# Two matmul layers behind a packed attention: plain fp32 products in 128x32 column tiles in place of three products of split operands

**Trace summary.** How to read it: one execution, slowest core, us unless ns; L and a number is a source line. 1 busy time by engine, 2 the same in 40 slices (tenths; PEclk the granted TensorE clock), 3 DMA queues, 4 the chain that set the end, 5 groups by cost and what they waited for, 6 DMA issues and landing times.

```text
span 1503.5 us, 23109 instructions
## 1 busy us (share of the span) xinstructions
PE 1482.1 (99%) x9764; PEld 1287.5 (86%) x9764; DVE 515.1 (34%) x942; ACT 559.0 (37%) x1105; POOL 47.6 (3%) x42
## 2 busy tenths in 40 slices
PE   6999999999999999999999999999999999999999
PEld 3889899999999999999888888888888888888887
DVE  5543343425344343545222222222222222222222
ACT  4655463545546354555222222222212222222222
POOL 0000000000000000001010000101010010101000
PEclk9999999999999999999999999999999999999999
DMA  7834344343433421234101010000101000010000
GB/s 253 290 115 135 116 126 124 126 105 132 113 138 109 141 101 48 82 106 141 58 0 57 0 56 0 29 29 0 57 0 56 1 29 29 0 57 0 28 1 29
DMA packets 94136, 113.44 MB, mean 75 GB/s; under 512 B 32848, under 2 KB 54096, under 8 KB 94032
## 3 DMA queue, kind: packets, MB, share of 16 engines
q1 hardware_dynamic: 94032, 111.96, 23.0%
HBM read 89.52 MB, written 22.41 MB: 74 GB/s over the span
## 4 chain that ended last, share of the span: by engine, by line
PE 97%; DVE 1%; ACT 1%; DMA 1%; issue 0%; SPq 0%; ACTq 0%
PE h_ps L558 9%; PE h_ps L560 9%; PE y_ps L574 9%; PE y_ps L572 9%; PE h_ps L559 9%; PE y_ps L573 9%; PE y_ps L539 9%; PE y_ps L538 9%; PE y_ps L537 9%; PE h_ps L520 5%; PE h_ps L522 4%; PE h_ps L521 4%; PE at_ps L449 2%; PE at_ps L407 1%; PE at_ps L429 1%; PE at_ps L385 1%
## 5 line engine op out<-in xcount | busy, mean ns | idle before, releaser
L682 ACT ACTIVATE t_h<-h_ps 128x512 f32<-128x512 f32 x144 | 86.1, 598 | 599.5 <-PE h_ps L560 599.5
L539 PE MATMUL y_ps<-g_hi,w_out_lo 128*128 128x288 f32 x1024 | 301.4, 294 | 0.0
L537 PE MATMUL y_ps<-g_hi,w_out_hi 128*128 128x288 f32 x1024 | 301.2, 294 | 0.0
L538 PE MATMUL y_ps<-g_lo,w_out_hi 128*128 128x288 f32 x1024 | 300.9, 294 | 0.0
L885 DVE TENSOR_TENSOR g_lo<-g_all,g_hi 128x512 fp32r<-128x512 f32 x144 | 99.7, 693 | 557.9 <-ACT g_hi L687 557.9
L876 DVE TENSOR_TENSOR g_lo<-g_all,g_hi 128x288 fp32r<-128x288 f32 x256 | 117.7, 460 | 344.8 <-ACT g_hi L678 343.7
L558 PE MATMUL h_ps<-up_hi,w_in_hi 128*128 128x512 f32 x576 | 224.1, 389 | 0.0
L560 PE MATMUL h_ps<-up_hi,w_in_lo 128*128 128x512 f32 x576 | 224.1, 389 | 0.0
L559 PE MATMUL h_ps<-up_lo,w_in_hi 128*128 128x512 f32 x576 | 224.1, 389 | 0.0
L572 PE MATMUL y_ps<-w_out_hi,g_hi 128*128 128x512 f32 x576 | 224.1, 389 | 0.0
L573 PE MATMUL y_ps<-w_out_hi,g_lo 128*128 128x512 f32 x576 | 224.1, 389 | 0.0
(11 more groups left out here) (89 smaller groups left out, 1501.8 us busy)
## 6 DMA issues: line engine op xcount, KB each, us to landing
w_in_raw<-in_moe_w_in SPq DMA_DIRECT2D x32, 1024.0 KB, 5.1
v_nat<-in_v SPq DMA_DIRECT2D x16, 640.0 KB, 5.0
kT<-in_k SPq DMA_DIRECT2D x16, 576.0 KB, 4.3
qT<-in_q SPq DMA_DIRECT2D x16, 576.0 KB, 3.9
x_layer<-y_sb SPq DMA_DIRECT2D x64, 144.0 KB, 2.8
up_lo<-x_layer SPq DMA_DIRECT2D x9, 1024.0 KB, 5.0
out_y<-y_sb SPq DMA_DIRECT2D x36, 256.0 KB, 2.3
w_raw<-in_moe_w_out SPq DMA_DIRECT2D x16, 512.0 KB, 3.7
```

The lines of the kernel that those rows point to most:

```text
L537: nc.tensor.matmul(y_ps[j][:, 0:HT], w_out_hi[:, c, js], gh, start=c == 0, stop=False)
L538: nc.tensor.matmul(y_ps[j][:, 0:HT], w_out_hi[:, c, js], gl, start=False, stop=False)
L539: last = nc.tensor.matmul(y_ps[j][:, 0:HT], w_out_lo[:, c, js], gh, start=False, stop=c == FC - 1)
```

**Timings so far.**

| | us |
|---|---|
| median of 3 runs (1505.42 to 1506.32) | 1505.87 |
| profiled execution, its own time | 1505.26 |
| its span in the profile | 1503.5 |
| TensorE matmul busy | 1482.1 (99%) |
| TensorE weight load busy | 1287.5 (86%) |
| ScalarE busy | 559.0 (37%) |
| VectorE busy | 515.1 (34%) |
| GpSimd busy | 47.6 (3%) |
| mean granted TensorE clock | 0.998 |

**Task.**

```python
def sm_attn(qq, kk, vv):                       # 8 batches x 8 heads, seq 576, head_dim 64, 32 packed queries
    s = scale * np.matmul(qq, kk.transpose(0, 1, 3, 2))
    s = s - np.max(s, axis=-1, keepdims=True)
    a = np.exp(s)
    a = a / (np.sum(a, axis=-1, keepdims=True) + 1e-09)
    return np.matmul(a, vv)
p_packed = sm_attn(p, k, v)
out = sm_attn(q, p_packed, p_packed)
x = out.transpose(0, 2, 1, 3).reshape(4608, 512)
h = x @ moe_w_in                               # 512 x 2048
sp = np.where(h > 20.0, h, np.log1p(np.exp(np.minimum(h, 20.0))))
x = (h * np.tanh(sp)) @ moe_w_out              # 2048 x 512
h = x @ moe2_w_in
return (h - np.tanh(h)) @ moe2_w_out
```

**Modification.** Every large product is made in plain fp32. A 128x128 block of weights is used as four matmuls with 128x32 weights, whose outputs go to partitions 0, 32, 64 and 96 of the PSUM bank; there is one such set where there were three fp32r matmuls. The hi and lo parts and all rounding and subtracting go away. The weights of layer 1 are loaded once and stay in SBUF, those of layer 2 are loaded into buffers of their own during the attention and after it. The down product of layer 1 runs three chunks behind the up product instead of two, with one extra down product at the chunks listed in `EXPS`. Copies of `packed_w`'s result and of the y banks are shared between ScalarE and VectorE, and the attention steps move to other chunks.

```diff
-    F32R = mybir.dt.float32r
+    CW = 32
+    NCT = P // CW
+    LAG1, LAG2 = 3, 2
+    EXPS = [3, 8, FC - 1, FC + 9] + [T * FC + c for T in range(2, NT1 - 2) for c in ((3, 7) if T % 2 == 0 else (7,))]
...
             def up1(T, c):
...
                 if n >= 2:
-                    pe.wait_ge(mish_ready, n - 1)
+                    pe.wait_ge(g_ready, n - 1)
...
                 for r in range(NR):
-                    w_hi, w_lo = (w[f // 2][:, f % 2 * NR + r, cols] for w in (up_hi, up_lo))
-                    x_hi, x_lo = (x[b % 2][:, r, tokens] for x in (a2_hi, a2_lo))
-                    nc.tensor.matmul(h1_ps[c % 2][:, 0:HT], w_hi, x_hi, start=r == 0, stop=False)
-                    nc.tensor.matmul(h1_ps[c % 2][:, 0:HT], w_hi, x_lo, start=False, stop=False)
-                    last = nc.tensor.matmul(h1_ps[c % 2][:, 0:HT], w_lo, x_hi, start=False, stop=r == NR - 1)
+                    for t in range(NCT):
+                        col = c % NF * P + t * CW
+                        last = nc.tensor.matmul(h1_ps[c % 2][t * CW:(t + 1) * CW, 0:HT],
+                                                up[f // 2][:, f % 2 * NR + r, col:col + CW], a2[b % 2][:, r, tokens],
+                                                start=r == 0, stop=r == NR - 1)
                 last.then_inc(h_done, 1)

             def down1(T, c):
...
-                    nc.tensor.matmul(y_ps[j][:, 0:HT], w_out_hi[:, c, js], gh, start=c == 0, stop=False)
-                    nc.tensor.matmul(y_ps[j][:, 0:HT], w_out_hi[:, c, js], gl, start=False, stop=False)
-                    last = nc.tensor.matmul(y_ps[j][:, 0:HT], w_out_lo[:, c, js], gh, start=False, stop=c == FC - 1)
+                    for t in range(NCT):
+                        col = j * P + t * CW
+                        last = nc.tensor.matmul(y_ps[j][t * CW:(t + 1) * CW, 0:HT], w1o[:, c, col:col + CW], g[:, n % 4, 0:HT],
+                                                start=c == 0, stop=c == FC - 1)
...
             def up2(T, c):
...
-                    nc.tensor.matmul(h2_ps[c % 4][:, :], w2_in_hi[:, kc, cols], x_hi, start=kc == 0, stop=False)
-                    nc.tensor.matmul(h2_ps[c % 4][:, :], w2_in_hi[:, kc, cols], x_lo, start=False, stop=False)
-                    last = nc.tensor.matmul(h2_ps[c % 4][:, :], w2_in_lo[:, kc, cols], x_hi, start=False, stop=kc == KC - 1)
+                    for t in range(NCT):
+                        col = c * P + t * CW
+                        last = nc.tensor.matmul(h2_ps[c % 4][t * CW:(t + 1) * CW, :], w2i[:, kc, col:col + CW], x[T % 2][:, kc, :],
+                                                start=kc == 0, stop=kc == KC - 1)
...
             def down2(T, c):
...
-                    nc.tensor.matmul(y_ps[j][:, :], gh, w_out_hi[:, c, :], start=c == 0, stop=False)
-                    nc.tensor.matmul(y_ps[j][:, :], gl, w_out_hi[:, c, :], start=False, stop=False)
-                    last = nc.tensor.matmul(y_ps[j][:, :], gh, w_out_lo[:, c, :], start=False, stop=c == FC - 1)
+                    for t in range(NCT):
+                        col = j * P + t * CW
+                        last = nc.tensor.matmul(y_ps[j][t * CW:(t + 1) * CW, :], g[:, n % 4, col:col + CW], w2o[:, c, :],
+                                                start=c == 0, stop=c == FC - 1)
...
+                    target = n + 1 - (LAG1 if n + LAG1 - LAG2 < NT1 * FC else LAG2) + (1 if n - 2 in EXPS else 0)
+                    while downs < target:
+                        down(downs)
+                        downs += 1
...
             def mish(n):
                 act.wait_ge(h_done, n + 1)
-                if n >= 2:
-                    act.wait_ge(g_lo_ready, n - 1)
-                nc.scalar.activation(g_all1[:, n % 2, :], h1_ps[n % 2][:, 0:HT], ACT.Mish).then_inc(mish_ready, 1)
-
-            def round_g1(n):
-                act.wait_ge(mish_ready, n + 1)
                 if n >= 4:
                     wait_down(act, n - 4)
-                nc.scalar.copy(g_hi[:, n % 4, 0:HT], g_all1[:, n % 2, :]).then_inc(g_hi_ready, 1)
+                nc.scalar.activation(g[:, n % 4, 0:HT], h1_ps[n % 2][:, 0:HT], ACT.Mish).then_inc(g_ready, 1)
```

More of the change, by code:

```diff
@@ L40, in mlp_attention_kernel @@
     NF = FF // FW
[L41 to L45, removed]
+    FPP = 2
+    NPC = FC // FPP
+    CW = 32
+    NCT = P // CW
+    LAG1, LAG2 = 3, 2
+    EXPS = [3, 8, FC - 1, FC + 9] + [T * FC + c for T in range(2, NT1 - 2) for c in ((3, 7) if T % 2 == 0 else (7,))]
+    by_keys = [nc.dram_tensor(f"by_keys{r}", (32, QH, NBP, 32), F32).ap() for r in range(NR)]
     x_layer1 = nc.dram_tensor("x_layer1", (DM, TOK), F32).ap()
@@ L53, in sb @@
             return ctx.enter_context(nc.sbuf_tensor(name, shape, dt))
[L56 to L61, removed]
+        w1o = sb(whole, "w1o", [P, FC, DM])
+        w2o = sb(whole, "w2o", [P, FC, DM])
+        w1i = sb(whole, "w1i", [P, NF, KC, FW])
+        up = [sb(whole, f"up{a}", [P, KC, FW]) for a in range(2)]
         with ExitStack() as ctx:
-            w_in_raw = sb(ctx, "w_in_raw", [P, 2, KC, FW])
             kT = sb(ctx, "kT", [P, NR, 2, S])
@@ L79, in mlp_attention_kernel @@
                       for i in range(2))
[L80 to L95, removed]
+        w2i = sb(whole, "w2i", [P, KC, FF])
+        x = [sb(whole, f"x{a}", [P, KC, TN]) for a in range(2)]
+        a2 = [sb(whole, f"a2_{a}", [P, NR, S]) for a in range(2)]
         packed = sb(whole, "packed", [P, NR, 2, D])
-        g_hi = sb(whole, "g_hi", [P, 4, TN], F32R)
-        g_lo = sb(whole, "g_lo", [P, 4, TN], F32R)
-        g_all1 = sb(whole, "g_all1", [P, 2, HT])
+        g = sb(whole, "g", [P, 4, TN])
+        t_h = sb(whole, "t_h", [P, 2, TN])
         y_sb = sb(whole, "y_sb", [P, KC, TN])
@@ L146, in mlp_attention_kernel @@
         a2n_ready, a2_ready = sem("a2n_ready"), sem("a2_ready")
[L147 to L154, removed]
+        w1i_in = [sem(f"w1i_in{i}") for i in range(NF)]
+        w1o_in, w2i_in, w2o_in = ([sem(f"{n}_in{i}") for i in range(NPC)] for n in ("w1o", "w2i", "w2o"))
+        pw_done = sem("pw_done")
+        pw_ready = [sem(f"pw_ready{r}") for r in range(NR)]
         x_in = [sem(f"x_in{i}") for i in range(2)]
[L156 to L160, removed]
+        h_done, t_ready, g_ready = sem("h_done"), sem("t_ready"), sem("g_ready")
+        g_used, y_done = sem("g_used"), sem("y_done")
+        y_drained = [sem(f"y_drained{i}") for i in range(2)]
         y1_stored, y2_stored = sem("y1_stored"), sem("y2_stored")
@@ L169, in wait_down, with wait_drained, wait_attention_over, drain_y_block @@
                 engine.wait_ge(y_done, (T + 1) * KC)
+        def wait_drained(engine, T, j):
+            engine.wait_ge(y_drained[j % 2], T * KC // 2 + j // 2 + 1)
+        def wait_attention_over(engine):
+            for r in range(NR):
+                engine.wait_ge(pw_ready[r], B * NF)
+            engine.wait_ge(a2_ready, NG + 2)
+        def drain_y_block(engine, copy, T, j):
+            n = HT if T < NT1 else TN
+            engine.wait_ge(y_done, T * KC + j + 1)
+            if 0 < T <= NT1:
+                engine.wait_ge(y1_stored, 16 * KC * T)
+            elif T > NT1:
+                engine.wait_ge(y2_stored, 16 * KC * (T - NT1))
+            copy(y_sb[:, j, 0:n], y_ps[j][:, 0:n]).then_inc(y_drained[j % 2], 1)
         def keys(j):
@@ L184, in halves, with key_blocks, a1T_blocks, rows_of_piece @@
             return t[:, :].rearrange("p (a c) -> p a c", a=2)
[L186 to L197, removed]
+        def key_blocks(t, first, end):
+            return t[:, first * P:end * P].rearrange("p (j h n) -> p j h n", j=end - first, h=QH)
+        def a1T_blocks(r, first, end):
+            return a1T[:, r].rearrange("p h j n -> p j h n")[:, first:end]
+        def rows_of_piece(w, i):
             return w.rearrange("(c p) n -> p c n", p=P)[:, i * FPP:(i + 1) * FPP, :]
@@ new lines, in load_w1i, with load_w1o, load_w2o, load_w2i @@
+            def load_w1i(n):
+                sp.dma_start(w1i[:, n], w1_in.rearrange("(c p) f -> p c f", p=P)[:, :, n * FW:(n + 1) * FW]
+                             ).then_inc(w1i_in[n], 16)
+            def load_w1o(i):
+                sp.dma_start(w1o[:, i * FPP:(i + 1) * FPP, :], rows_of_piece(w1_out, i)).then_inc(w1o_in[i], 16)
+            def load_w2o(i):
+                sp.dma_start(w2o[:, i * FPP:(i + 1) * FPP, :], rows_of_piece(w2_out, i)).then_inc(w2o_in[i], 16)
+            def load_w2i(i):
+                cols = slice(i * FPP * P, (i + 1) * FPP * P)
+                sp.dma_start(w2i[:, :, cols], w2_in.rearrange("(c p) f -> p c f", p=P)[:, :, cols]).then_inc(w2i_in[i], 16)
@@ L287, in _ @@
             load_q(0, 1)
[L288 to L295, removed]
+            load_w1i(0)
+            load_w1o(0)
+            load_w1i(1)
+            load_w1o(1)
+            load_w1i(2)
+            load_w1o(2)
+            load_w1i(3)
+            load_w1o(3)
             load_kp(1, 0)
-            load_w1_out(4)
```

(375 more changed lines are left out.)

325 lines of the change are left out of this document (55 added, 270 removed).

**After the run.** Change in run time: +22.3%.

The changed kernel takes 1841.13 us (median of 4 runs, 1840.6 to 1842.18) against 1505.8 us: a ratio of 1.2228 (95% interval 1.2206 to 1.2249), slower by 335 us.

The account below looks back on a forecast made before the run. TensorE was taken to bound the kernel from end to end. Blocks of layer 1 and layer 2 gave 783 + 1037 = 1820 us; with some 105 us of the rest, about 1925 us, slower by 28%, range 1830 to 1985.

Parts of the forecast that it names:

- TensorE bounds the kernel: Whole kernel: TensorE is busy for 99% of the span, so time follows the price of one 128x128 block of weights.
- relief of the other engines: ScalarE and VectorE, at 37% and 34%: the rounding and subtracting taken from them lies off the path.
- A block needs two rounds of four records: Large products after the change: a block is four plain fp32 matmuls, eight records, of which four run at a time.
- The strongest way to the other side: Large products: all eight records of a block run at once, one round, 0.26 and 0.45 us, about 1040 us; chance 0.17.
- the price of a round: Large products: about 0.9 ns a column and round, so a block costs 0.51 us for 288 columns, 0.90 for 512.
- The remaining 105 us: Attention, start and end: 116 us before, some 105 us after, as the start waits less for split parts.
- The deeper lag has nothing to hide: Layer 1: running the down product three chunks behind the up product instead of two hides nothing.

**Why the prediction was right.**

The forecast was 1925 us, slower, in a range of 1830 to 1985 us; the kernel took 1841.13 us against 1505.8 us. The direction and the mechanism held; one term of the sum was too large.

**The main cause.** A 128x128 block of weights times 512 columns costs 0.86 us as plain fp32 where three fp32r matmuls cost 0.68 us; times 288 columns 0.485 us where they cost 0.393 us. With 1152 and 1536 such blocks that is 207 + 141 = 348 us by these steps, for a measured loss of 335 us; most of the difference is found below, in the remaining time. This is shown: with only the products put into the kernel before, all its splitting and staging kept, the kernel took 1843.17 us, 2 us more than the whole change.

**TensorE bounds the kernel, and relief of the other engines is worth nothing.** Right. ScalarE fell from 559 to 318 us busy and VectorE from 515 to 267 us, loads from HBM by 29 MB, and all of it together, with the new lag and the moved attention steps, was worth 2 us.

**A block needs two rounds of four records.** Right. A plain fp32 matmul leaves two records in the trace, so the four tiles of a block leave eight, and the prediction had four run at a time. The trace after shows four records joining every 0.43 us, two rounds to a block. With one full-width plain fp32 matmul in place of the four tiles the kernel took 1843.86 us, two records of 0.43 us to a block, so the tiles bring next to nothing, 2.7 us. The Trainium skill, "FP8 and Floating Point Precision", section "TensorE Precision Notes", says that true fp32 takes four passes through the array. The trace agrees in time, though it does not show the passes themselves: two records of 0.43 us for 512 columns are 2.0 cycles of 2.4 GHz a column each, four in all.

**The strongest way to the other side, all eight records of a block at once and about 1040 us.** (Its two prices, 0.26 and 0.45 us, with the 105 us of the rest add up to 1023 us.) It did not happen: the trace after shows four records joining at a time, and not eight. With two of the four tiles left out the kernel still took 1839.23 us, so the two records of one tile follow each other however many neighbours run beside them. Nor were the rounds of 64 columns paced by issue: their price lies on one line with those of 288 and 512 columns, as shown below.

**The step that was off: the price of a round.** The prediction read 0.46 us for 512 columns and 60 ns for 64 columns from short bursts of the attention, made 0.9 ns a column of them, and came to 0.90 and 0.51 us a block, 1820 us in all. In a steady stream a block costs 0.86 and 0.485 us, 1736 us in all: 84 us less, which is the whole miss. The working also has a slip: two rounds at 0.9 ns a column are 0.92 and 0.52 us, 1858 us in all. So the price was 122 us too high, and rounding it down took 38 us of that back, which was luck.

Windows that begin with the two bursts in the trace before show what made the price high. The number behind x is how many records have begun by the end of the window; first the 512 columns, then the 64:

```profile
99.70:99.71 0.01, 0.00 (x1) 1.00 0.00 0
99.70:100.16 0.46, 0.45 (x8) 1.00 0.00 0
99.70:100.17 0.47, 0.46 (x10) 1.00 0.00 0
...
238.76:238.77 0.01, 0.00 (x1) 1.00 0.00 0
238.76:238.84 0.08, 0.07 (x4) 1.00 0.00 0
238.76:238.85 0.09, 0.08 (x5) 1.00 0.00 0
238.76:238.90 0.14, 0.13 (x8) 1.00 0.00 0
238.76:238.91 0.15, 0.14 (x10) 1.00 0.00 0
238.76:239.18 0.42, 0.41 (x28) 1.00 0.00 0
238.76:239.19 0.43, 0.42 (x30) 1.00 0.00 0
```

With 64 columns the second round of four begins 80 ns behind the first (238.76 to 238.84). From the third to the eighth (238.90 to 239.18) five rounds take 0.28 us, 56 ns each. So the first round of the burst cost about 25 ns more than the others. With 512 columns the second round stands 0.45 to 0.46 us behind the first, where a steady stream takes 0.43 us: about 25 ns again. Both readings held this start, so their agreement was no proof of the price. The three steady prices, 56, 242.5 and 429 ns a round for 64, 288 and 512 columns, lie on one line: 0.83 ns a column, two cycles of 2.4 GHz, with about 3 ns besides.

**The remaining 105 us.** The size was right, the reason was not. The prediction gave this rest 116 us before and 105 us after, because the start would wait less for split parts. But the kernel before with only the products changed, whose span is 1841.8 us, leaves 1841.8 - 1736 = 106 us with the old start and its wait of 5.8 us for a split part, so the start is not where those 11 us lie. The traces show that they lie in the products of layer 1. Summed from the starts of the records, these take 627 us before, 23 more than the 604 of the price, and 757 us after, 12 more than 745. Some 6 of the 11 us come from the first block behind each of the 78 attention steps. Lines of the kernel before, of the kernel after, and of the one with full-width plain fp32 matmuls:

```profile
639.78 0.40 PE L520 MATMUL h_ps<-a_hi,up_hi 128*128 128x288 f32 x1
640.02 0.30 PE L521 MATMUL h_ps<-a_lo,up_hi 128*128 128x288 f32 x1
...
713.38 0.29 PE L539 MATMUL y_ps<-g_hi,w_out_lo 128*128 128x288 f32 x1
...
433.05 1.18 PE L523 MATMUL h_ps<-a,up 128*32 128x288 f32 x16
434.05 2.12 PE L540 MATMUL y_ps<-g,w1o 128*32 128x288 f32 x32
...
433.16 1.24 PE L521 MATMUL h_ps<-a,up 128*128 128x288 f32 x4
434.23 2.10 PE L535 MATMUL y_ps<-g,w1o 128*128 128x288 f32 x8
```

Before, the first step behind an attention step takes 0.24 us where others take 0.13. After, the first two blocks take 1.00 us where two blocks of a stream take 0.97, and with full-width matmuls 1.07 us. So this extra 0.1 us goes with weights of 128 columns, in either number format; that their longer load is the reason is likely but not shown. The other 5 us are the price before, which was read from nine steps: over the 557 steps from 639.78 to 713.38 us it is 132 ns a step, 396 ns a block and not 393.

**The deeper lag has nothing to hide.** Right: with a lag of two chunks and no extra down products the kernel took 1841.0 us.

**What to carry to other kernels.**

Where TensorE is busy throughout, compare two number formats by the time from one matmul's start to the next, per block of weights: here three fp32r products, 393 ns for 288 columns and 680 ns for 512, beat one plain fp32 product at 485 and 860 ns, and the engines that were relieved had been idle for most of the time anyway. Side by side column tiles fill an array that narrow weights would leave empty; a product that already has 128 columns of weights gains next to nothing from being cut into them. Take a price from a steady stream, and if only short bursts are at hand, leave out their first step.

**What the runs showed of the hardware.**

- Column tiles run fully side by side: in the kernel after, four blocks of four 128x32 tiles (32 records) took 3.44 us, and with two tiles of each block left out (16 records) they took 3.43 us. Left out tiles save no time.
- A round of plain fp32 records cost 56, 242.5 and 429 ns for 64, 288 and 512 columns, and the first round of a burst about 25 ns more.
- In a steady stream the weight load of a plain fp32 block of full width, 190 ns, was hidden behind the 0.43 us of its neighbours: the kernel with 128x128 weights took 1843.86 us, that with 128x32 weights and loads of 110 ns 1841.13 us. Behind an attention step the wide weights cost about 0.1 us once.
- Counted as four passes a block, plain fp32 streamed a little better than fp32r: 0.86 us for four times 512 columns is 215 ns a pass, where an fp32r matmul took 227 ns. Three fp32r matmuls in place of four such passes were worth more than that.
